# Steps of up to three tiles of one expert, with x by w1 as three products of split parts

**Profiler page.** The page is one execution under the profiler, slowest core; times in us unless marked ns, Lnnn a source line. Parts: engine busy times, 40 slices in busy tenths (PEclk is TensorE's granted clock), DMA queues, the critical chain, the costliest instruction groups (busy, mean ns, idle before and its releaser), DMA issues.

```text
span 375.4 us, 10323 instructions
## 1 busy us (share of the span) xinstructions
PE 351.7 (94%) x3278; PEld 342.0 (91%) x3279; DVE 206.2 (55%) x537; ACT 136.8 (36%) x285; POOL 165.2 (44%) x294
## 2 busy tenths in 40 slices
PE   6699999898999999999999997999999999999990
PEld 6679888798999999999999996899999999999990
DVE  5977776877895545555555593834115544155110
ACT  4567767124552222122222341024125555155210
POOL 4999972335564333322222262416234444244311
PEclk9999999899999999999999999799999999999997
DMA  7989962689994111011012401197189995691100
GB/s 237 415 333 327 401 255 86 182 280 390 390 396 153 42 42 32 32 42 42 31 32 63 189 26 33 33 331 254 44 286 350 336 338 186 249 323 36 31 23 18
DMA packets 31472, 68.41 MB, mean 182 GB/s; under 512 B 5525, under 2 KB 21188, under 8 KB 31312
## 3 DMA queue, kind: packets, MB, share of 16 engines
q1 hardware_dynamic: 27696, 57.76, 42.9%
q0 software_dynamic: 3744, 10.23, 8.4%
HBM read 59.15 MB, written 10.14 MB: 185 GB/s over the span
## 4 chain that ended last, share of the span: by engine, by line
PE 78%; DMA 9%; POOL 3%; DVE 3%; issue 2%; SPq 1%; ACT 1%; POOLq 0%; ACTq 0%; DVEq 0%
PE p_h L1264 37%; PE p_o L1286 29%; DMA nat<-in_rkv 5%; DMA w_sb<-in_moe_w 3%; PE p_xt L1241 2%; PE p_o L1095 2%; PE p_sc L1175 1%; PE p_x L1134 1%; PE p_y L1160 1%; POOL prod L555 1%; POOL prod L553 1%; DMA xg<-x_rows,src_idx 1%; PE p_sl L1208 1%; PE p_y L1145 1%; POOL sc L562 1%
## 5 line engine op out<-in xcount | busy, mean ns | idle before, releaser
L1264 PE MATMUL p_h<-xT,w_sb 128*128 128x128 f32 x1296 | 149.3, 276 | 2.1 <-DMA w_sb<-in_moe_w 1.2
L1264 PEld LDWEIGHTS p_h<-xT,w_sb 128*128 128x128 f32 x1296 | 148.3, 192 | 2.8 <-DMA w_sb<-in_moe_w 1.5
L1027 DVE SCALAR_TENSOR_TENSOR h_lo<-p_h,h_hi 128x512 fp32r<-128x512 f32 x54 | 37.3, 691 | 80.1 <-ACT h_hi L789 78.9
L1044 DVE CUSTOM_DVE_ANT_0 lg_prod<-y_row,wg_all 128x384 f32<-128x384 f32 x112 | 55.7, 553 | 41.7 <-ACT y_row L799 41.6
L1286 PE MATMUL p_o<-w_hi,h_hi 128*128 x216 | 75.3, 349 | 0.0
L789 ACT ACTIVATE h_hi<-p_h 128x512 fp32r<-128x512 f32 x54 | 32.3, 598 | 112.7 <-PE p_h L1264 112.7
L1286 PE MATMUL p_o<-w_lo,h_hi 128*128 x216 | 73.1, 338 | 0.0
L1286 PE MATMUL p_o<-w_hi,h_lo 128*128 x216 | 73.1, 338 | 0.0
L596 POOL TENSOR_TENSOR dst_mark<-zeros 128x1 f32<-128x1 f32 x54 | 15.0, 278 | 105.9 <-DVE y_row L1044 66.3
L875 DVE TENSOR_TENSOR w_lo<-w_raw,w_hi 128x1024 fp32r<-128x1024 f32 x36 | 41.9, 1220 | 7.5 <-ACT w_hi L686 7.5
L596 POOL TENSOR_TENSOR src_mark<-zeros 128x1 f32<-128x1 f32 x54 | 19.5, 362 | 49.0 <-PE p_xt L1241 33.6
(11 more groups left out here) (183 smaller groups left out, 361.2 us busy)
## 6 DMA issues: line engine op xcount, KB each, us to landing
w_raw<-in_moe_w SPq DMA_DIRECT2D x12, 1536.0 KB, 9.9
w_sb<-in_moe_w SPq DMA_DIRECT2D x12, 1536.0 KB, 9.3
nat<-in_rkv SPq DMA_DIRECT2D x11, 576.0 KB, 9.0
krT<-in_kr_by_dim SPq DMA_DIRECT2D x12, 512.0 KB, 8.3
x_rows<-x_rows SPq DMA_DIRECT2D x12, 192.0 KB, 2.6
out<-zeros SPq DMA_DIRECT2D x1, 2304.0 KB, 15.7
wg_all<-in_moe_w_gate_by_expert SPq DMA_DIRECT2D x1, 1536.0 KB, 7.9
xg<-x_rows,src_now POOLq DMA_INDIRECT x27, 4.0
```

The lines of the kernel that those rows point to most:

```text
L1027: stt(h_lo[:, at, :], p_h[n][:, :, :], 0.0, h_hi[:, at, :].bitcast(F32), ALU.max, ALU.subtract).then_inc(h_ready[layer], 1)
L1044: last = nv.tensor_tensor_reduce(out=lg_prod[:, n, :], in0=y_row[par][:, 0:DM], in1=wg2_all[:, e, :], op0=ALU.mult, op1=ALU.add, scale=1.0 ...
L1264: last = mm(p_h[half][:, f, :], w1_sb[place][:, c, col:col + P], xT[:, c, :], start=(c == 0), stop=(c == DC - 1))
```

**Starting point.**

| what | value |
|---|---|
| time, median of 3 (lowest to highest) | 377.14 us (376.93 to 377.3) |
| the profiled execution: time, span | 377.3 us, 375.4 us |
| busy: TensorE, VectorE, ScalarE, GpSimd | 351.7, 206.2, 136.8, 165.2 us |
| chain that ended last: TensorE; of it L1264 (x by w1), L1286 (h by w2) | 78%; 37%, 29% |
| tiles computed: in layer 0 (scatters of its rows), in both layers | 15, 27 |
| pieces of w2 split on VectorE (three an expert) | 36 |
| windows (us) with the three pieces split at an expert's first tile, layer 0 | 84:94, 94:103, 103:113, 209:219 |
| the same, layer 1 (none for the last expert) | 250:260, 279:289, 289:299, 299:308, 308:318, 328:338, 338:348 |
| one logit reduction on VectorE: duration, start to start | 0.55 us, 0.48 us |
| one indirect gather on GpSimd, issue | 1.07 us |
| TensorE in 230:250, between the layers | busy 17.34 us, granted clock 0.83 |

**Task.**

```python
N, D, E, F = (1536, 384, 8, 1024)
def _moe_ref(x, modality_id, w_gate, modality_bias, w1, w2):
    logits = x @ w_gate + modality_bias[modality_id]
    e_idx = np.argmax(logits, axis=1)
    ...                                  # gate_w: softmax weight of the chosen expert
    for e in range(E):
        mask = e_idx == e
        if not mask.any():
            continue
        h = np.maximum(x[mask] @ w1[e], 0.0)
        out[mask] = gate_w[mask, None] * (h @ w2[e])
# second layer: the same without bias, at most capacity = 384 rows of an expert kept,
# the others' rows of the output zero; all in float32
```

**Change tried.** A step takes up to three tiles (SUB = 3) of one expert. If the step has two or three tiles, x is split into a high and a low part on ScalarE and VectorE, w1 is split too (once for an expert, in three pieces, a step ahead), and x by w1 is three products in fp32r over 256 or 384 tokens moving; a step of one tile keeps the float32 product. Rows of step s are computed one after another in the second product, and the transposes of the next step's tiles are put among the matmuls of its first row. Only the step's last row has its logits computed during the next step; the others' follow within the step. A count of three is kept for every step: small filler DMAs stand for the missing gathers and scatters. Expert weights of several tiles are loaded w1 first. The plan's order is changed in the router, and the loop is one step a turn instead of two tiles.

```diff
-    NSLOT = NT + E - 1
+    SUB = 3
+    NSTEP = E + (N - E) // (SUB * T)
...
+            def hidden_wide(place, n):
+                per = FC // (4, 8)[n - 2]
+                pe.wait_ge(xT_ready[layer], SUB * s + SUB)
+                wait_pos(pe, h_ready[layer], FC * s)
+                pe.wait_ge(w1_ready, DC * (g + 1))
+                hi, lo = w1_hi[place], w1_lo[place]
+                for k in range(FC // per):
+                    if k >= 4:
+                        pe.wait_ge(h_ready[layer], FC * s + (k - 3) * per)
+                    for i in range(per):
+                        col = (k * per + i) * P
+                        for c in range(DC):
+                            for m, (lhs, rhs) in enumerate(((hi, xT_hi), (hi, xT_lo), (lo, xT_hi))):
+                                last = mm(p_h[k % 4][:, i * n * T:(i + 1) * n * T], lhs[:, c, col:col + P],
+                                          rhs[:, c, 0:n * T], start=(c == 0 and m == 0), stop=(c == DC - 1 and m == 2))
+                    last.then_inc(h_made[layer], per)
...
+            def out_rows(n):
+                for u in range(n):
+                    if u == 0:
+                        wait_pos(pe, y_scaled[layer], SUB * s)
+                    elif u == 2:
+                        pe.wait_ge(y_scaled[layer], SUB * s + 1)
+                    for f in range(FC):
+                        if u == 0:
+                            if f % 3 == 0:
+                                turn_next(f // 3)
+                            if f == 0:
+                                pe.wait_ge(w2_ready, NPC * (g + 1))
+                            pe.wait_ge(h_ready[layer], FC * s + f + 1)
...
+            # ScalarE in a step, after the hidden parts: x of the next step, w1 and w2 of the next expert
+                    for u in range(SUB):
...
+                            x_high(layer, s + 1, u, p_xt, SUB - u)
+                        with act.If(splits_w1 > 0):
+                            by_place(act, g_next, w1_high_piece(u))
+                with act.If(splits > 0):
+                    by_place(act, g_next, split_high)
...
+                        rows_out(layer, s, n)
...
+            # GpSimd: the first gathers of a layer, and the end of a step
+                gather(layer, 0, src_idx[layer][:, 0:1])        # at sources_known
+                    others(layer, subs, lambda u: src_idx[layer][:, u:u + 1])   # after the plan
...
+            def scatter_end(layer, s, others_read=False):
...
+                        pool.wait_ge(rows_sent[layer], SENT0 + 16 * SUB * s + 16 * (n - 1))
+                        mark(dst_mark, dst_copied[layer])
+                        for u in range(n, SUB):
+                            no_rows(sent_marks[u], rows_sent[layer])
...
+                pool.wait_ge(rows_sent[layer], SENT0 + 16 * SUB * s + 16 * (SUB - 1))
...
+                scatter(layer, 0, dst_end[:, :])
...
-            sp.wait_ge(rows_sent[0], 16 * last)
+            sp.wait_ge(rows_sent[0], SENT0 + 16 * SUB * last + 16 * (SUB - 1))
             sp.dma_start(lg[:, :, :], x2[:, DM:XW].rearrange("(c p) e -> p c e", p=P)).then_inc(lg2_loaded, 16)
```

More of the change, by code:

```diff
@@ L171, in chain_program @@
         w2_raw.append(sb("w2_raw1", [P, FC * DM]))
+        w1_hi = [sb(f"w1_hi{n}", [P, DC, F], F32R) for n in range(2)]
         lg_sum = sb("lg_sum", [P, NT, E])
@@ L342, in chain_program @@
         dst_copied = each("dst_copied")
-        x_gathered = [each(f"x_gathered{h}") for h in range(2)]
+        x_gathered = [each(f"x_gathered{u}") for u in range(SUB)]
         x_turned = each("x_turned")
+        xT_high = each("xT_high")
         xT_ready = each("xT_ready")
@@ L493, in experts @@
                 sp.wait_ge(ends_sent, layer + 1)
-                sp.load(end_regs, plan_ends[layer][0:1, :])
-                end = [sp.snap(r, min_val=0, max_val=NSLOT) for r in end_regs]
                 sp.reg_mov(older_end, 0)
[L497 to L502, removed]
+                sp.reg_mov(last_end, sp.value_load(plan_ends[layer][0:1, 0:1], min_val=0, max_val=NSTEP))
+                with sp.Fori(1, E) as e:
+                    end = sp.value_load(plan_ends[layer][0:1, bass.ds(e, 1)], min_val=0, max_val=NSTEP)
+                    multi = sp.value_load(plan_multi[layer][0:1, bass.ds(e, 1)], min_val=0, max_val=1)
+                    before = sp.snap(last_end, min_val=0, max_val=NSTEP)
+                    with sp.If(end > before):
+                        expert(layer, layer, e, multi)
+                        sp.reg_mov(older_end, before)
+                        sp.reg_mov(last_end, end)
             for q in range(XRING):
@@ L628, in tile, with scatter @@
-            def tile(layer, j, par, what):
-                gather(layer, j + AHEAD, par)
-                if isinstance(j, int) and j == 0:
+                gp.indirect_dma_start(out=xg[u][:, 0:width], out_offset=None, in_=src[:, :],
+                                      in_offset=bass.IndirectOffsetOnAxis(ap=rows, axis=0))\
+                    .then_inc(x_gathered[u][layer], 16)
+            def scatter(layer, buf, rows):
+                width, dst = (XW, x2) if layer == 0 else (DM, out)
+                gp.indirect_dma_start(out=dst[:, :],
+                                      out_offset=bass.IndirectOffsetOnAxis(ap=rows, axis=0),
+                                      in_=y_row[buf][:, 0:width], in_offset=None, bounds_check=N - 1,
+                                      oob_is_err=False).then_inc(rows_sent[layer], 16)
@@ new lines, in _, with no_rows, others @@
+            slot_end = pool.alloc_register("slot_end")
+            subs_end = pool.alloc_register("subs_end")
+            now = pool.alloc_register("pool_code")
+            def no_rows(of, signal):
+                gp.dma_start(of[0:1, :], zeros[0:1, 0:1]).then_inc(signal, 16)
+            def others(layer, subs, rows):
+                for u in range(1, SUB):
+                    with pool.If(subs > u):
+                        gather(layer, u, rows(u))
+                    with pool.If(subs < u + 1):
+                        no_rows(gather_marks[u], x_gathered[u][layer])
@@ new lines, in mark_by, with gathers @@
+            def mark_by(of, signal, count):
+                gp.tensor_tensor(of[:, :], zeros[:, 0:1], zeros[:, 0:1], ALU.add).then_inc(signal, count)
+            def gathers(layer, s, subs):
+                pool.wait_ge(x_turned[layer], SUB * s)
+                wait_pos(pool, src_copied[layer], 3 * (s - 1))
+                for u in range(1, SUB):
+                    pool.wait_ge(x_gathered[u][layer], 16 * s)
+                mark(src_mark, src_copied[layer])
+                gp.tensor_copy(src_now[:, :], src_idx[layer][:, bass.ds(SUB * s, SUB)]).then_inc(src_copied[layer], 1)
+                pool.wait_ge(src_copied[layer], 3 * (s - 1) + 2)
+                mark(src_mark, src_copied[layer])
+                gather(layer, 0, src_now[:, 0:1])
+                others(layer, subs, lambda u: src_now[:, u:u + 1])
@@ L633, in tile, with step @@
+            def step(layer, s, what, load_next):
+                _, subs, _, _ = fields(pool, what)
+                _, subs_next, _, _ = fields(pool, load_next())
+                with pool.If(subs_next > 0):
+                    gathers(layer, s + 1, subs_next)
+                if isinstance(s, int):
                     pool.wait_ge(gates_known, layer + 1)
@@ L635, in tile @@
                 else:
[L636 to L649 removed]
+                    scatter_end(layer, s - 1)
@@ new lines, in step @@
+                for n in range(2, SUB + 1):
+                    with pool.If(subs == n):
+                        for u in range(n - 1):
+                            wait_pos(pool, posted[layer], (SUB - 1) * s + u)
+                            pool.wait_ge(rows_sent[layer], SENT0 + 16 * SUB * s + 16 * u)
+                            if layer == 0:
+                                pool.wait_ge(row_mid, (SUB - 1) * s + u + 1)
+                            else:
+                                pool.wait_ge(y_scaled[1], SUB * s + u + 1)
+                            mark_by(post_mark, posted[layer], 1 if u < n - 2 else SUB - 1 - u)
+                            scatter(layer, n - 1 - u, dst_now[:, u:u + 1])
@@ new lines, in step, with start, first @@
+                pool.reg_mov(slot_end, SUB * s + subs - 1)
+                pool.reg_mov(subs_end, subs)
+            def start(layer):
+                pool.wait_ge(sources_known, layer + 1)
+                gather(layer, 0, src_idx[layer][:, 0:1])
+                no_rows(sent_marks[0], rows_sent[layer])
+                def first(what):
+                    _, subs, _, _ = fields(pool, what)
+                    others(layer, subs, lambda u: src_idx[layer][:, u:u + 1])
+                return all_steps(pool, layer, now, step, first)
@@ L651, in onehots, with end @@
+            def end(layer, last):
+                scatter_end(layer, last, layer == 0)
```

(123 more changed lines are left out.)

560 lines of the change are left out of this document (333 added, 227 removed).

**Predicted.** TensorE was taken to bound both expert stages, so its savings move the end. Wide products save 22 us, costs take 13, net 9: 368 us predicted, range 361 to 377.

**Effect.** The kernel now needs 16.7% more time.

| kernel | median us | ratio to the kernel before |
|---|---|---|
| before | 377.22 (376.93 to 377.34) | 1 |
| changed | 441.62 (439.31 to 446.94) | 1.1671, 95% interval 1.1621 to 1.1721 |

The profiled execution of the changed kernel took 441.11 us, with a span of 439.4 us. The ratio compares only executions in the faster of the device's two states; one of the changed kernel's four, 446.94 us, was in the slower one.

The account below looks back on a forecast made before the run.

Parts of the forecast that it names:

- the term for branches: In the steps of both layers: the second row's wait for ScalarE, and branches, together cost 1.5 us.
- the products: x by w1 on TensorE: a step of three saves 3.4 us, of two 2.1; four of each save 22 us.
- strongest way to the slower side: Hidden product: weight load holds 256-moving matmuls at 176 ns, 16 us worse, 384 us; no own chance, slower overall 0.10.
- The other costs: Costs set against the products' saving, between layers, in steps and at the end: together 13 us, branch term included.
- The small filler DMAs: Between layers, a filler within the reload delay of about 4 us; at the end, last scatter waits for one, 1 us.
- The start of layer 1: Layer 1's first step waits for two more gathers issued after the plan and for its low parts: 2.5 us.
- The split of w1 for the wide experts behind a lone tile: Splitting w1 there holds TensorE about 1 to 2 us, three times: 4 us.
- From the last row of layer 0 to the sum of logits: Between layers, reload waits for last step's first-row logits, scatter and filler; the add starts about 4 us later relative to TensorE.

**Why the prediction was wrong.**

The forecast was 368 us, 9 less than before. The changed kernel took 441.62 us for 377.22.

**Main cause: TensorE, and the other engines less, waited for code to be fetched.** The changed step carries six bodies of the hidden product (three widths, two weight places) and three of the second product, of which a step runs one of each. The matmul instructions in TensorE's built program grew from 1460 to 2979, all instructions of VectorE from 682 to 1325 and of ScalarE from 547 to 1155. With the same work in straight code, its choices written in for this input, the changed kernel took 394.95 us: 46.7 of the 64.4 us lost are this. Written in on TensorE alone it took 406.64 us, so 35.0 us are TensorE's and the other 11.7 us the other engines', taken in this order. The kernel before gained 1 us from the same treatment.

The step that failed is the term for branches. The forecast had 1.5 us for branches and the second row's wait for ScalarE together, and no term at all for bringing code; measured were 46.7 us, some thirty times as much.

Code fetching was also provoked by itself. The kernel before with two never-run bodies of 144 matmuls leapt over in each tile took 624.48 us, and TensorE's code queue carried 125 blocks of 16 KB in place of 19. With 48 matmuls leapt over it took 379.93 us.

**It is mostly the first passes that cost.** In the changed kernel TensorE's code came in two bursts, 11 blocks between 80 and 137 us and 11 between 270 and 338 us, at the beginning of each layer, and none between 137.5 and 270 us. Against straight code the changed kernel lost 26.4 us in the two lone tiles of layer 0 (55.1 for 28.7) and 8.9 in the first two steps of layer 1 (48.3 for 39.4), where code came. Where none came on that queue it lost 2.5 us in the last five steps of layer 0 (117.9 for 115.4), although its steps of two tiles there run bodies that had not run before, and 4.7 us in the last six of layer 1 (87.8 for 83.2). So branches and their register work, with what the other engines fetch, made some 7 us in eleven steps, and most of the price is paid while a layer's code is not there yet. The kernel with the long leaps is another case: it fetched to its end, about four more blocks a tile.

The Trainium skill, in "Runtime: NRT & Kernel Launch", section "Instruction fetch mechanics", says that code is brought in blocks of 16 KiB ahead of a straight run, and that a taken branch to a place outside the blocks held must wait for its block. The 16 KB packets and the gaps that no event ends agree with that, and so does the straight kernel, which fetched 23 blocks for TensorE without such gaps in its lone tiles.

**Why the first tiles lost most.** The two lone tiles of layer 0 took 55.1 us for 22.0 in the kernel before. Their steps come first, so their code and that of the loop arrive then, while weights fill the DMA engines: the gap within twelve like matmuls was 4.83 us in a window with a DMA share (the busy share of the 16 DMA engines) of 0.99, and the gaps before and behind the second lone tile's hidden product, at shares of 0.50 and 0.45, were 2.85 and 3.03 us. That longer gaps come of the DMA engines' load fits these gaps; no run separated it. TensorE's granted clock was 0.64 and 0.83 in windows that hold gaps, so that it ran for part of the time at 1.2 GHz and not 2.4, and each lone tile's hidden product took 7.24 us at a granted clock of 0.76, where the first tile's had taken 5.62 us at 1.00 in the kernel before. The second followed a gap. The first came ahead of all of them, so its slow clock is not theirs, and its cause is open.

**What was right: the products.** 384 moving took 175.6 ns and 256 moving 118.8 ns a matmul, forecast as 176 and 120. Against 5.36 us a tile a step of three saves 3.4 us and a step of two 2.2 us, 22.4 us for four of each; the forecast said 22. The 13 tiles after the lone ones took 11.2 us less, 13.7 less in straight code. The forecast's strongest way to the slower side, a weight load that holds 256 moving at 176 ns and makes the kernel 384 us, did not occur: the loss came from elsewhere.

**The other costs: forecast at about 12 us, measured at about 41.** In straight code the changed kernel is still 18.9 us slower than the kernel before in straight code (394.95 against 376.07) while it saves 22.4 us in products, so side costs are some 41 us. This alone would have made the forecast wrong. Between these two traces the costs, with the saving of the products taken out, lie here: the lone tiles of layer 0 7.0 us, from its last row to the sum of logits 6.4, the router 2.2, from the sources to layer 1's first product 8.8, layer 1's tiles 10.7, the end 4.8. One by one:

- The small filler DMAs were forecast as a part of 4 us between the layers and 1 us at the end. Taking all 38 away gave 12.0 us (394.95 to 382.97). They stand in GpSimd's order and queue, and a scatter, a gather or ScalarE's next row waits behind them: layer 1's tiles took 4.6 us less, the end 5.1 us less, the way to the sum of logits 2.1 us less.
- The start of layer 1 was forecast at 2.5 us more. In straight code the way from the sources to the first hidden product was 13.7 us, for 4.95 in the kernel before in straight code: the third gather was issued after the plan, and travelled 6.83 us beside 3 MB of weights. Gathers first, weights behind them, gave 3.7 us.
- The split of w1 for the wide experts behind a lone tile was forecast at 4 us for three places. Leaving it out for the two pairs of layer 1 gave 2.9 us, so the order of the term was right there. The third place, ahead of layer 0's eleven tiles, was not tried without it.
- The gather of the second tile, issued only after the first has been turned, was not in the forecast. It took 7.38 us beside the weights, but issuing it early gave only 1 us: the tile's product began 3.3 us sooner and the next step did not. It is no large cost of its own.
- The router took 2.2 us longer in straight code, which was not in the forecast. Its tables have 36 places for 22; that this is the reason was not tested.
- From the last row of layer 0 to the sum of logits the forecast expected about 4 us more. It was 7.0 more (10.5 us for 3.5), and 4.4 more without fillers (7.9 us). Two orders of VectorE's work brought no gain on the kernel without fillers (384.62 and 382.92 us for 382.97), nor did a third that took w1's low part ahead of the reload (378.79 for 378.21).

With choices written in, no fillers, gathers first, the second tile gathered early and the last logits ahead of the split of w2, the kernel took 377.06 us: all that the wide products save is just what the remaining costs take. They are still some 22 us, by its trace 5.8 in the lone tiles, 3.4 to the sum of logits, 2.2 in the router, 4.8 to layer 1's first product and 6.5 in layer 1's tiles. What each of them is made of is open; and that kernel serves one input only, since its plan is in its code.

**What to carry to other kernels.**

Before a loop whose steps are chosen on the chip gets another variant, add up the length of its bodies on each engine, and look at when the packets of the code queues come, not only at how many there are: written in straight code the kernel before carried 41 for 32 and was no slower. The changed loop paid in its first passes, and with 7 or 8 steps a layer it has few over which to spread that. Cheap probe: put a never-taken body of the planned length into the old kernel and time that alone. Keep small completions out of queues that weights and gathers share: count real transfers instead of filling up with empty ones, and issue a step's gathers ahead of the loads that would travel with them.

**What was not expected of the hardware.**

- Leaping over 288 matmuls that never ran, in each of 27 tiles, cost 247 us; over 48, 3 us. Each further block of 16 KB cost some 2.3 us, an estimate from 247 us and 106 blocks.
- The changed loop, with nine bodies for the two products on TensorE, stopped fetching once its first passes were over (no packet on q8 in 132 us), while the loop with the long leaps fetched in every tile to its end.
- A fetch can stop TensorE in the midst of a straight row of like matmuls: 4.83 us between the ninth and the tenth of twelve, soon after a leap.
- A four-byte filler DMA took 6.57 us from issue to landing in a stretch of layer 1 where weights were loading, where the median of its kind was 2.3 us:

```profile
352.71 6.57 DMA sent_mark<-zeros
...
sent_mark<-zeros POOLq DMA_DIRECT2D x20, 0.0 KB, 2.3
gather_mark<-zeros POOLq DMA_DIRECT2D x18, 0.0 KB, 3.5
```

The first of these lines is from the chain of the changed kernel, the others are its DMA issues: count, KB each, median us to landing.
